# Preparing the second pair of heads: order of loads, copies and constants at the start of an attention, routing and feed-forward kernel

## The diff under test

- The bf16 and folding constants are made by Pool after it has split v of head 0, instead of by VectorE ahead of its first step. One semaphore, consts_ready, tells of them.
- Pool pairs up q and k of pair 1 first, then splits v, makes the constants, splits v of head 1, and only then issues its eight small loads (gate weights, modality, alpha); it pairs up pair 2 ahead of its loop.
- In steps 0 to 7 the units of pair 1 are no longer one a step from step 0: none in steps 0 and 1, both halves of q in step 2 and of k in step 3 (the second in bank 4, which the head's output takes later), then one feature half a step.
- Raw q and k are loaded three pairs ahead in the loop instead of two, and the first loads of pair 1 go out ahead of v.
- The six copies of k of pair 0 are issued on ScalarE's queue, the six of q stay on the first queue.

```diff
@@
...
             sem("x_stored"))
-        comb_ready = sem("comb_ready")
+        consts_ready = sem("consts_ready")
         zeros_set, y_zeroed = sem("zeros_set"), sem("y_zeroed")
@@
...
         AHEAD = {"q": 2, "k": 1, "fq": 1, "fk": 1}
-        UNIT_0 = [("q", 0), ("q", 1), ("k", 0), ("fq", 0), ("fq", 1), ("k", 1)]
+        EARLY_UNITS = [[], [], [("q", 0, 1), ("q", 1, 1)], [("k", 0, 1), ("k", 1, 1)],
+                       [("fq", 0, 1)], [("fq", 1, 1)], [("fk", 0, 1)], [("fk", 1, 1)]]
         FIRST_UNITS = [(kind, hf, 0) for kind in ("q", "k", "fq", "fk") for hf in range(2)]
-        def unit_at(n):
-
-            if n < len(UNIT_0):
-                return UNIT_0[n] + (1,)
+        def units_at(n):
+
+            if n < len(EARLY_UNITS):
+                return EARLY_UNITS[n]
             j, s = divmod(n, 2 * QT)
...
                 half = (n - 8) // 3
-                return ("fold", half, None) if 0 <= half < 2 * BH else None
+                return [("fold", half, None)] if half < 2 * BH else []
             kind, hf = UNIT[s]
             pair = j + AHEAD[kind]
-            return (kind, hf, pair) if pair < PAIRS else None
+            return [(kind, hf, pair)] if pair < PAIRS else []
+
+        def place(at):
+            return lane[0] if at == 0 else o_ps
@@
...
-            def stack_k(pair, heads=range(2)):
+            def stack_k(pair):
...
                     sp.wait_ge(score_made, 2 * QT * (pair - 1))
-                for hd in heads:
+                for hd in range(2):
                     of = TOP if hd == 0 else BOT
@@
...
                 b, col = pair // KD, pair % KD
+                if pair:
+                    sp.wait_ge(x_stored, 16 * pair)
                 sp.wait_ge(norm_done, 4 * pair + 4)
@@
...
             stack_q(0, (0,))
-            stack_k(0, (0,))
-            load_v(0)
             load_q(1)
             load_k(1)
+            load_v(0)
             stack_q(0, (1,))
-            stack_k(0, (1,))
             sp.dma_start(cst[:, N_EARLY:N_CONST], consts[:, N_EARLY:N_CONST]).then_inc(rest_in, 16)
             load_v(1)
+            load_q(2)
+            load_k(2)
             stack_q(1)
-            load_q(2)
+            stack_k(1)
             stack_feats("fq", 1)
-            stack_k(1)
-            load_k(2)
             load_v(2)
             stack_feats("fk", 1)
+            load_q(3)
             sp.wait_ge(zeros_set, 2)
             load_v(3)
+            load_k(3)
             for i in range(2):
@@
...
                 store_x(j - 1)
-                sp.wait_ge(x_stored, 16 * j)
-                if j + 2 < PAIRS:
-                    load_q(j + 2)
                 if j + 1 < PAIRS:
                     stack_feats("fk", j + 1)
+                if j + 3 < PAIRS:
+                    load_q(j + 3)
                 if 2 * j + 3 < BH:
...
                     zero_block(i)
+                if j + 3 < PAIRS:
+                    load_k(j + 3)
                 if j + 2 < PAIRS:
-                    load_k(j + 2)
                     stack_q(j + 2)
@@
...
             pool.wait_ge(feat_zeroed, 4)
+            pair_up("q", 1)
+            pair_up("k", 1)
             split_v(0)
+            pool.memset(ones_b[:], 1.0)
+            pool.wait_ge(rest_in, 16)
+            for to, name in ((tri_b[:], "tri"), (iota_b[:], "iota"), (tile_no_b[:], "tile_no"),
+                             (token_b[:, 0], "token_hi"), (token_b[:, 1], "token_lo")):
+                pool.tensor_copy(to, C[name])
+            for par, at in ((0, E), (1, 0)):
+                pool.tensor_copy(comb4[:, :, par, at:at + HD], C["fold"].unsqueeze(1).broadcast_to([P, KD, HD])
+                                 ).then_inc(consts_ready, 1)
+            split_v(1)
             for hf in range(2):
@@
...
                            allow_slow_non_contiguous=True).then_inc(alpha_in, 16)
-            pair_up("q", 1)
-            pair_up("k", 1)
-            split_v(1)
+            pair_up("q", 2)
+            pair_up("k", 2)
             for n in range(STEPS + QT + 2):
                 j, s = divmod(n, 2 * QT)
-                if s == 6 and j + 2 < PAIRS:
+                if s == 6 and j and j + 2 < PAIRS:
                     pair_up("q", j + 2)
-                if s == 9 and j + 2 < PAIRS:
+                if s == 9 and j and j + 2 < PAIRS:
                     pair_up("k", j + 2)
@@
...
                 if half == 0:
-                    pe.wait_ge(comb_ready, 2)
+                    pe.wait_ge(consts_ready, 2)
                     pe.wait_ge(gate_in, 112)
@@
...
                         pe.wait_ge(ot_ready, half)
+                    else:
+                        pe.wait_ge(qk_lo_done, turned_no("k", 1, 1) + 1)
                     pe.wait_ge(v_split_done, head + 1)
@@
...
             keep_warm(WARM[4], 3)
-            in_lane = ("fq", 1, 0)
+            held = [("fq", 1, 0), ("fq", 0, 0)]
             for n in range(STEPS + QT):
@@
...
                     values(n - 5)
-                unit = unit_at(n)
-                if unit is not None:
-                    wait_unit(in_lane)
-                    make_unit(unit, lane[0])
-                    in_lane = unit
+                for at, unit in enumerate(units_at(n)):
+                    wait_unit(held[at])
+                    held[at] = unit
+                    make_unit(unit, place(at))
...
             pe.wait_ge(part_ready, 1)
+            pe.wait_ge(consts_ready, 2)
             pe.matmul(cnt_ps, ones_b[:], per_part_b[:], start=True, stop=True).then_inc(count_made, 1)
@@
...
                 high(unit, bank[:, 4 + i % 4, 0:HALF])
+            act.wait_ge(qk_hi_done, 4)
+            for hd, of in ((0, TOP), (1, BOT)):
+                act.dma_start(ak[TOP, 0, hd].bitcast(F32), k_hi[of].bitcast(F32)).then_inc(k_stacked[hd], 16)
+                act.dma_start(ak[BOT, 0, hd].bitcast(F32), k_hi[of].bitcast(F32)).then_inc(k_stacked[hd], 16)
+                act.wait_ge(qk_lo_done, 4)
+                act.dma_start(bk[of, 0, hd].bitcast(F32), k_lo[of].bitcast(F32)).then_inc(k_stacked[hd], 16)
             for n in range(STEPS + QT):
@@
...
                     turned(n - 2, 1)
-                unit = unit_at(n)
-                if unit is not None:
-                    high(unit, lane[0])
+                for at, unit in enumerate(units_at(n)):
+                    high(unit, place(at))
@@
...
             def step(n):
-                unit = unit_at(n)
-                half = unit[1] if unit is not None and unit[0] == "fold" else None
+                units = units_at(n)
+                half = units[0][1] if units and units[0][0] == "fold" else None
                 if n < STEPS:
@@
...
                     normalise(half, lane[0])
-                elif unit is not None:
-                    low(unit, lane[0])
+                else:
+                    for at, unit in enumerate(units):
+                        low(unit, place(at))
@@
...
-            dve.memset(ones_b[:], 1.0)
-            dve.wait_ge(rest_in, 16)
-            for to, name in ((tri_b[:], "tri"), (iota_b[:], "iota"), (tile_no_b[:], "tile_no"),
-                             (token_b[:, 0], "token_hi"), (token_b[:, 1], "token_lo")):
-                dve.tensor_copy(to, C[name])
-            dve.tensor_copy(comb4[:, :, 0, E:COMB], row(C["fold"], KD)).then_inc(comb_ready, 1)
-            dve.tensor_copy(comb4[:, :, 1, 0:HD], row(C["fold"], KD)).then_inc(comb_ready, 1)
             for n in range(STEPS + QT):
@@
...
             dve.wait_ge(logits_step, BH)
+            dve.wait_ge(consts_ready, 2)
             then(dve.tensor_reduce(mx[:], logits[:], AX.X, ALU.max))
```

## The computation

```python
# attention over (batch 2, heads 8, seq 768, head_dim 64): pairs count only where their 6 hash bits agree
q_bucket = sum(2**i * (q @ proj > 0)); k_bucket = sum(2**i * (k @ proj > 0))
mask = q_bucket[:, :, :, None] == k_bucket[:, :, None, :]
scores = where(mask, (q @ k^T) / 8, -1e9)
attn = softmax(scores); x = (attn @ v) as rows (1536, 512)
# top-1 routing over 8 experts, with a bias by modality
logits = x @ w_gate + modality_bias[modality_id]; e = argmax(logits)
x = softmax(logits)[e] * (relu(x @ w1[e]) @ w2[e])          # 512 -> 1024 -> 512
# feed-forward, 512 -> 2048 -> 512
h = x @ w_in; out = (max(h, 0) + alpha * min(h, 0)) @ w_out
```

## Baseline

| | before |
|---|---|
| time, median of 3 runs | 747.74 us (746.54 to 748.36) |
| the profiled execution's own time | 747.06 us |
| its span | 745.2 us |
| PE busy | 700.0 us, 94% of the span |
| DVE / ACT / POOL busy | 477.8 / 355.3 / 214.1 us |
| share of TensorE in the chain that ended last | 81% |
| largest PE wait in the first 100 us | 7.9 us, once, for POOL's q_pair |
| DMA share from 10 to 20 us | 0.99 |

### Profiler output for the unedited kernel

How to read it: one execution, slowest core, us unless ns; L and a number is a source line. 1 busy time by engine, 2 the same in 40 slices (tenths; PEclk the granted TensorE clock), 3 DMA queues, 4 the chain that set the end, 5 groups by cost and what they waited for, 6 DMA issues and landing times.

```text
span 745.2 us, 12151 instructions
## 1 busy us (share of the span) xinstructions
PE 700.0 (94%) x4071; PEld 618.1 (83%) x4072; DVE 477.8 (64%) x892; ACT 355.3 (48%) x684; POOL 214.1 (29%) x295
## 2 busy tenths in 40 slices
PE   6599999999999994989999999999999999999995
PEld 3489999999999983778999988788888888888884
DVE  4499899899999877911217011766676766766663
ACT  2388787787887871511225111433343333433331
POOL 2545546455554450611102060500005100020002
PEclk9599999999999997999999999999999999999998
DMA  6676656665665003998101130200003000010001
GB/s 162 141 212 145 184 141 180 170 164 166 143 180 127 21 22 113 297 346 324 42 28 56 56 113 14 70 1 0 0 0 113 0 0 0 1 57 0 0 0 57
DMA packets 40381, 71.71 MB, mean 96 GB/s; under 512 B 7244, under 2 KB 19228, under 8 KB 39828
## 3 DMA queue, kind: packets, MB, share of 16 engines
q1 hardware_dynamic: 33124, 56.58, 27.3%
q0 software_dynamic: 3472, 10.55, 4.6%
q10 hardware_dynamic: 3744, 4.07, 1.6%
HBM read 33.98 MB, written 16.78 MB: 68 GB/s over the span
## 4 chain that ended last, share of the span: by engine, by line
PE 81%; DMA 5%; DVE 4%; issue 3%; POOL 2%; SPq 2%; ACT 1%; POOLq 0%; ACTq 0%; DVEq 0%
PE bank L779 7%; PE bank L956 6%; PE bank L946 6%; PE bank L947 6%; PE bank L948 6%; PE bank L957 6%; PE bank L958 6%; PE bank L796 4%; PE bank L763 4%; PE bank L798 4%; PE bank L764 3%; PE bank L897 3%; PE bank L901 3%; PE bank L899 3%; PE bank L877 3%; PE bank L876 3%
## 5 line engine op out<-in xcount | busy, mean ns | idle before, releaser
L1026 ACT ACTIVATE probs<-bank,raffine 128x768 f32<-128x768 f32 x96 | 95.2, 992 | 36.5 <-DVE raffine L1239 36.5
L1233 DVE TENSOR_REDUCE rmin<-bank 128x1 f32<-128x768 f32 x96 | 91.3, 951 | 6.9 <-PE bank L764 5.4
L779 PE MATMUL bank<-cst,probs 128*128 128x128 f32 x576 | 81.5, 276 | 2.7 <-DVE pt_lo L1247 2.2
L1515 DVE SCALAR_TENSOR_TENSOR ht_lo<-bank,ht_hi 128x512 fp32r<-128x512 f32 x28 | 19.0, 688 | 99.2 <-ACT ht_hi L1105 99.1
L665 POOL DMA_INDIRECT out<-o_sb,token_s x12 | 12.1, 1008 | 238.6 <-ACT o_sb L1173 158.4
L779 PEld LDWEIGHTS bank<-cst,probs 128*128 128x128 f32 x576 | 68.2, 141 | 11.0 <-issue 5.2
L946 PE MATMUL bank<-x_hi,wi_hi 128*128 128x512 f32 (+1 forms) x196 | 75.8, 387 | 0.7 <-DVE x_lo L1547 0.7
L956 PE MATMUL bank<-wo_hi,g_hi 128*128 128x512 f32 x192 | 75.1, 391 | 1.3 <-DVE g_lo L1566 1.3
L1247 DVE TENSOR_TENSOR pt_lo<-bank,pt_hi 128x384 fp32r<-128x384 f32 x128 | 70.2, 552 | 8.4 <-ACT pt_hi L1043 6.7
L947 PE MATMUL bank<-x_lo,wi_hi 128*128 128x512 f32 (+1 forms) x196 | 75.4, 385 | 0.0
L948 PE MATMUL bank<-x_hi,wi_lo 128*128 128x512 f32 (+1 forms) x196 | 75.4, 385 | 0.0
(11 more groups left out here) (220 smaller groups left out, 1622.9 us busy)
## 6 DMA issues: line engine op xcount, KB each, us to landing
w_raw<-in_moe_w SPq DMA_DIRECT2D x8, 1024.0 KB, 11.8
y_slots<-zeros SPq DMA_DIRECT2D x13, 512.0 KB, 3.9
ak<-k_hi SPq DMA_DIRECT2D x32, 192.0 KB, 3.6
ff_raw<-in_moe_w_in SPq DMA_DIRECT2D x4, 1024.0 KB, 12.3
ff_raw<-in_moe_w_out SPq DMA_DIRECT2D x4, 1024.0 KB, 12.4
y_slots<-y_sb ACTq DMA_DIRECT2D x14, 256.0 KB
aq<-q_hi SPq DMA_DIRECT2D x16, 192.0 KB, 3.5
aq<-q_lo SPq DMA_DIRECT2D x16, 192.0 KB, 3.8
```

Of the source, the lines that this page charges most:

```text
L779: mm = pe.transpose(lane[1 + hf][:, t * P:t * P + P], probs[:, m % 3, kt * P:kt * P + P], C["ident"])
L1026: act.activation(probs[:, m % 3, :].rearrange("p (a c) -> p a c", a=2), s_ps[m % 2], ACT.Exp, bias=raffine[:, col, 1:2], scale=raffine[:, ...
L1233: dve.tensor_reduce(rmin[:, n % 12, 1:2], s_ps[n % 2], AX.XY, ALU.min).then_inc(rmin_done, 1)
```

## On the chip

Change in run time: -0.75%.

The kernel after took 742.21 us (median, 741.28 to 743.04), the one before 748.05 us in the same comparison (746.54 to 748.52). The ratio is 0.9925, with a 95% interval of 0.9906 to 0.9944: faster by 5.6 us, between 4.2 and 7.0. The profiled execution of after took 742.49 us with a span of 740.6 us.

What follows compares the result with a forecast made beforehand. The prediction took the start's waits, then Pool, to bound the first 43 us and TensorE's own work the rest to 290 us; 3.4 us gained, perhaps 0.5 lost, some tenths more: 747.7 - 3.7 = 744.0 us, range 739.0 to 747.5.

Steps and rivals of the forecast that it cites:

- behind the start TensorE is bound by its own work: Behind the start, up to 290 us, TensorE waits little, so loading raw q and k further ahead changes nothing there.
- the two waits: In the start, TensorE's 7.89 us for Pool's q and VectorE's 13.23 us for the constants' load both go.
- Pool as the new limit: In the start, Pool takes up probabilities at 36 us; TensorE's second values step starts about 39 instead of 42.52: 3.4 us gained.
- the constants' load: In the start, Pool stands for this load until about 25 us, before making the constants in an estimated 2 us.
- The loss by the low clock: In the start, TensorE idles ahead of its second values step; its work at the low clock takes perhaps 0.5 us back.
- some tenths: In the start, 1.2 us of constants off VectorE and the earlier pair 2 give some tenths of a us.
- ScalarE's wait for the second head's copies of q: In step 2, unit q still waits on ScalarE until these copies have landed, at 23 to 25 us.
- The way to end slower that was feared: Pool's late gate and modality loads hold VectorE in step 6 and all engines past 45 us: about 750 us; slower 0.09.
- The first scores: In the start, copies of k on a second queue bring them from 16.1 to about 15 us.

## Review

### Why the prediction was right, and which of its steps was wrong

**Outcome.** 744.0 us were forecast, in a range of 739.0 to 747.5, with faster as the likeliest case; 742.21 us were measured, 5.6 us below the kernel before by the ratio. Direction and range held. That the number came so near is in part luck: the start was forecast to give all of 3.7 us and gave 2.3, and 4.0 us came from a part of the change that was put at nothing.

**The main cause, which the forecast denied.** It said that behind the start TensorE is bound by its own work, so that loading raw q and k further ahead changes nothing. That step failed: these loads are the larger part of the gain. In the kernel before Pool stood 22.4 us for raw q and 17.1 us for raw k between 50 us and the end of attention, and Pool works in order: behind each of these waits stand splits of probabilities that TensorE's values steps (the products of probabilities with v) need. The raw load of q went out only after the rows of the pair before were normalised and stored. One such place of the kernel before, in the timelines of SyncE's queue, Pool and PE:
```profile
73.76 0.62 SPq L421 DMA_DIRECT2D x_rows<-x_out  x1
...
77.56 0.39 SPq L372 DMA_DIRECT2D q_raw<-in_q  x1
```
```profile
80.66 0.95 POOL L551 COPY q_pair<-q_raw 128x384 f32<-128x384 f32 x2 [4.95 <-DMA q_raw<-in_q]
...
82.15 0.99 POOL L572 TENSOR_TENSOR pt_lo<-p_raw,pt_hi 128x384 fp32r<-128x384 f32 x1
```
```profile
81.70 0.82 PE L779 MATMUL bank<-cst,probs 128*128 128x128 f32 x6
83.29 0.41 PE L796 MATMUL bank<-pt_hi,v_split 128*128 128x384 f32 x1 [0.78 <-POOL pt_lo L572]
```
Pool was ready at 75.7 us. The rows were sent off at 73.76 us, the load of q behind them was issued at 77.56 us and had landed at 80.66, and TensorE then stood 0.78 us for the split that Pool had put off. With only the raw loads of the kernel before put one pair further ahead, Pool's waits for them fell from 39.5 to 0.5 us and the kernel took 743.49 us, 4.0 us less (2.8 to 5.0). With the new start kept and the loads put back, it took 745.81 us, and of the gain only 2.3 us were left. With only the wait for the stored rows taken away from ahead of the load of q, it took 747.42 us, no change within the interval: Pool's wait moved on to k (14.3 + 24.2 us).

Why was it overlooked? TensorE's listed waits for Pool from 50 us to the end of attention are only 1.2 us, and the forecast took TensorE there as bound by its own work. Yet 4.5 us were to be had. The list is short because a wait is counted from the end of the work before it, and for TensorE the profile models that end. In the place shown, the values step starts 1.59 us after the transposition ahead of it (81.70 to 83.29). The same two steps in the kernel before with the raw loads further ahead:
```profile
82.09 0.82 PE L782 MATMUL bank<-cst,probs 128*128 128x128 f32 x6
82.67 0.42 PE L799 MATMUL bank<-pt_hi,v_split 128*128 128x384 f32 x1
```
There it is 0.58 us. So 1.0 us was lost where 0.78 is listed; 0.24 us of it lie under the drawn length of the transposition (0.82 us). Behind Pool's waits that end at 111.69 and 175.68 us the values step comes 0.3 to 0.4 us late in the same way, with no wait listed. A fold adds a finished half head to an output, 32 times in all. From the fold at 80.32 us to the one at 223.80 it is 143.5 us in the kernel before, and between the same folds with the loads ahead 139.0 (80.72 to 219.70): there the whole 4.5 us lie. The clearer sign was the other engine's wait for DMA, 39.5 us, with work for TensorE behind it.

**The start: mechanism right, term too large.** The forecast had the two waits go (7.9 us of TensorE for Pool's q, 13.2 us of VectorE for the constants), then Pool as the new limit: the constants' load, 5.6 us for issuing the small loads, first probabilities at 36 us, second values step at 39 us in place of 42.52. Measured were 37.10 and 40.34 us, with a 4.53 us wait of TensorE for Pool. So 3.4 us (by its own times 3.5) were forecast there and 2.2 came; at the first fold it is 1.6 us. The mis-sized term is the constants' load: it landed at 26.66 us, not 25, which is more than the 1.1 us that Pool was late; Pool's own work behind it took 10.4 us where 11.1 were summed. The loss by the low clock was forecast well: TensorE came back from its wait at 0.52 us a matmul where 0.34 is its length at full clock, and from the second values step to the first fold it took 7.48 us (40.34 to 47.82) where the kernel before took 6.88 (42.52 to 49.40), 0.6 us given back, near the 0.5 forecast. The rest of the sum doesn't hold together: 3.4 less 0.5 is 2.9 us, so that 3.7 us needs 0.8 us from what it calls some tenths, and no row shows them. By the comparison of the kernel that has only the new start, the start is worth 2.3 us (1.0 to 3.6).

ScalarE's wait for the second head's copies of q held as forecast, but ended at 26.11 us and not at 23 to 25. The way to end slower that was feared, VectorE held by the late loads of gate and modality, did not come: it took the modality up at 43.42 us without a wait for it (44.70 us before).

That Pool's small loads are this limit was shown: with them issued first, while Pool is idle, the second values step started at 36.40 us without a wait and the kernel took 738.38 us, about 3.4 us less than the kernel after.

**The first scores.** They were forecast at about 15 us instead of 16.1, by two queues in place of one. They came at 16.75 us, 0.65 us later. The timeline of the two queues in the kernel after:
```profile
9.40 1.25 SPq L399 DMA_DIRECT2D bq<-q_hi  x1
10.70 1.91 SPq L376 DMA_DIRECT2D q_raw<-in_q  x1
```
```profile
8.97 0.74 ACTq L1076 DMA_DIRECT2D ak<-k_hi  x1
9.74 1.67 ACTq L1078 DMA_DIRECT2D bk<-k_lo  x1
11.45 2.06 ACTq L1075 DMA_DIRECT2D ak<-k_hi  x1
```
The first head's copies are all issued by 11.4 us instead of 12.8, and yet the copy that TensorE waited for, issued at 9.40 us, lands 7.3 us later, near 16.7 us. The DMA engines are at 1.02 of their time from 10 to 20 us (0.99 before). The raw load of q now goes out at 10.70 us (13.84 before) and the second head's copies of k from 11.45 us (17.17 before), so that they share the engines with the first head's; that this is the cause is argued, not shown. The Trainium skill, "DMA: Bandwidth & Descriptors", section "Queues, rings and completion order", says that each DMA engine takes turns between the queues that have work for it, packet by packet. The trace doesn't show such turns, only that the second queue did not bring the copies' landing forward; no run here put the copies of k back alone.

**What was given back behind attention.** The forecast had nothing here. The last fold of attention starts 6.1 us earlier (278.8 us, 284.9 before), but the span ends only 4.6 us earlier (740.6 us, 745.2 before). In both kernels TensorE waits 1.8 to 1.9 us for the rows of the experts' second block, and its clock falls behind that wait only in the kernel after. Stretches of the kernel after, and the same work before:
```profile
314.00:318.00 4.00, 4.00 (x13) 3.17 (x12) 0.69 (x1) 0.02 (x1) 1.93 (x2) 0.64 0.97 285
```
```profile
320.00:324.00 4.00, 4.00 (x19) 3.30 (x18) 0.69 (x1) 0.15 (x1) 1.94 (x2) 1.00 0.99 284
```
A granted clock of 0.64 is a mean of the two levels, 2.4 and 1.2 GHz (1.00 and 0.50). From the transposition of that block's second tile to the next block it takes 24.88 us (312.73 to 337.61) instead of 23.33 (318.86 to 342.19): the 1.5 us. In their one profiled execution each, all three kernels with the new start show it: the kernel after 24.88 us, the one with the raw loads put back 24.61, the one with the small loads first 24.90. The three with the old start do not: the kernel before 23.33 us, the one with the raw loads ahead 23.28, the one with the wait moved 23.29. In the kernel after the clock had risen at 293.0 us (0.50 in the microsecond before, 1.00 behind), 1.7 us ahead of the first rows (294.70); in the kernel before it rose between 300 and 301 us (mean 0.69), less than 1 us ahead of them (300.99). What in the order of the work decides whether the clock falls was not isolated and stays open.

### What to carry to other kernels

Look for waits of a helper engine for a load, when that engine's in-order stream has work for the busiest engine behind them: here 39.5 us of such waits cost 4 us, though the busiest engine showed 1.2 us of waits for the helper. The time from one landmark of the busiest engine to the next shows such a cost where its listed waits don't. Put the loads earlier by a whole stage; taking one wait off their queue only moved the helper's wait to the next load. When a wait at the start is removed, write down the helper's stream to its end: whatever it issues or copies ahead of the first thing that others need (here 5.6 us of small loads) is the new limit, and belongs into its idle time, ahead of them.

### What was not expected of the hardware

Splitting twelve copies of 192 KB over two queues did not bring the first six forward while the DMA engines were full (first scores 16.75 us against 16.10), and eight small loads of 6 to 8 KB put ahead of them, 3.89 to 9.45 us, went with first scores 2.8 us later again (19.55 us). At the same place of the program, waits of 1.78, 1.79 and 2.17 us were followed by a fall of TensorE's clock, and waits of 1.89, 1.90 and 1.92 us in three other kernels by none; the fall cost about 1.5 us in a block of 23.3 us.
